# The state sums of a tile's two chunks in two runs, with the first chunk's outputs ahead of them

**Profiler page.** The page is one execution under the profiler, slowest core; times in us unless marked ns, Lnnn a source line. Parts: engine busy times, 40 slices in busy tenths (PEclk is TensorE's granted clock), DMA queues, the critical chain, the costliest instruction groups (busy, mean ns, idle before and its releaser), DMA issues.

```text
span 959.5 us, 23927 instructions
## 1 busy us (share of the span) xinstructions
PE 905.5 (94%) x10467; PEld 742.0 (77%) x10467; DVE 559.0 (58%) x749; ACT 331.5 (35%) x551; POOL 197.5 (21%) x179
## 2 busy tenths in 40 slices
PE   5799899969996999799899999999999999999998
PEld 3688778858785887587778888888888888888887
DVE  7888647734773576357534455555555555555553
ACT  6853543434343424342444441121221211211212
POOL 6762405411350144023303450000000000000000
PEclk7799999999999999999999999999999999999999
DMA  8551243034103411240118010010010100100000
GB/s 271 168 181 68 57 124 110 3 79 144 68 13 68 143 69 40 43 141 2 25 48 305 1 66 1 1 66 0 0 66 0 63 2 0 66 0 0 33 1 33
DMA packets 25433, 61.64 MB, mean 64 GB/s; under 512 B 3424, under 2 KB 11616, under 8 KB 22816
## 3 DMA queue, kind: packets, MB, share of 16 engines
q1 hardware_dynamic: 25136, 59.59, 20.5%
q10 hardware_dynamic: 208, 0.72, 0.3%
HBM read 46.15 MB, written 9.44 MB: 58 GB/s over the span
## 4 chain that ended last, share of the span: by engine, by line
PE 87%; DVE 4%; issue 4%; SPq 2%; DMA 2%; ACT 1%; POOL 0%; DVEq 0%; POOLq 0%
PE ph L873 26%; PE ph L823 14%; PE acc L882 13%; PE acc L883 12%; PE acc L886 12%; PE ps L651 4%; SPq L500 2%; PE ps L739 2%; DVE prob L1189 1%; PE ps L805 1%; DMA kT<-trees 1%; DVE trees L1322 1%; DMA q_early<-q 1%; ACT g L1092 1%; PE py L805 1%
## 5 line engine op out<-in xcount | busy, mean ns | idle before, releaser
L1111 ACT ACTIVATE g_hi<-g 128x512 fp32r<-128x512 f32 x192 | 121.2, 631 | 431.2 <-PE acc L886 338.4
L1392 DVE TENSOR_TENSOR g_lo<-g,g_hi 128x512 fp32r<-128x512 f32 x192 | 143.9, 750 | 190.2 <-ACT g_hi L1111 189.9
L882 PE MATMUL acc<-g_hi,w_lo 128*128 128x512 f32 x576 | 227.0, 394 | 1.0 <-issue 0.9
L873 PE MATMUL ph<-x_hi,w_hi 128*128 128x512 f32 x576 | 226.3, 393 | 0.0
L873 PE MATMUL ph<-x_lo,w_hi 128*128 128x512 f32 x576 | 225.6, 392 | 0.0
L883 PE MATMUL acc<-g_hi,w_hi 128*128 128x512 f32 x576 | 224.3, 389 | 0.0
L886 PE MATMUL acc<-g_lo,w_hi 128*128 128x512 f32 x576 | 224.2, 389 | 0.0
L823 PE MATMUL ph<-x_hi,w_lo 128*128 128x512 f32 (+1 forms) x579 | 168.5, 400 | 2.7 <-DVE w_lo L1356 2.5
L882 PEld LDWEIGHTS acc<-g_hi,w_lo 128*128 128x128 f32 x576 | 108.1, 188 | 26.1 <-issue 2.8
L823 PEld LDWEIGHTS ph<-x_hi,w_lo 128*128 128x128 f32 x579 | 107.8, 191 | 26.1 <-DVE w_lo L1356 3.0
L873 PEld LDWEIGHTS ph<-x_hi,w_hi 128*128 128x128 f32 x576 | 109.7, 190 | 23.5
(11 more groups left out here) (153 smaller groups left out, 629.5 us busy)
## 6 DMA issues: line engine op xcount, KB each, us to landing
a_t<-alpha SPq DMA_DIRECT2D x5, 1024.0 KB, 7.4
k_t<-k SPq DMA_DIRECT2D x5, 1024.0 KB, 5.3
v_s<-v SPq DMA_DIRECT2D x10, 512.0 KB, 5.8
kT<-trees SPq DMA_DIRECT2D x72, 64.0 KB, 2.0
x<-x_out SPq DMA_DIRECT2D x6, 768.0 KB, 9.6
trees<-x SPq DMA_DIRECT2D x6, 768.0 KB, 5.1
q_w<-q SPq DMA_DIRECT2D x10, 384.0 KB, 5.8
out<-prob SPq DMA_DIRECT2D x5, 768.0 KB, 3.8
```

The lines of the kernel that those rows point to most:

```text
L873: mm = pe.matmul(ph[:, f % 2, :], w_hi[:, f, kt * 128:(kt + 1) * 128], x[:, kt, :], start=False, stop=(x is x_lo and kt == KT - 1))
L882: pe.matmul(acc[:, m, :], w_lo[:, f, part], g_hi[:, f % 2, :], start=(f == 0), stop=False)
L1111: act.activation(g_hi[:, f % 2, :], g[:, f % 2, :], ACT.Copy).then_inc(g_hi_made, 1)
L1392: dve.tensor_tensor(g_lo[:, f % 2, :], g[:, f % 2, :], g_hi[:, f % 2, :].bitcast(F32), ALU.subtract).then_inc(g_lo_made, 1)
```

**Old kernel.**

- median of 3 runs: 964.71 us (963.77 to 967.8)
- the profiled execution, its own time: 961.22 us
- its span in the profile: 959.5 us
- PE (TensorE matmul) busy: 905.5 us, 94% of the span
- PEld (TensorE weight load) busy: 742.0 us, 77%
- DVE (VectorE) busy: 559.0 us, 58%
- ACT (ScalarE) busy: 331.5 us, 35%
- POOL (GpSimd) busy: 197.5 us, 21%
- mean granted TensorE clock: 0.977
- share of PE in the chain that ended last: 87%

**Reference program.**

```python
for t in range(S):
    state = alpha[:, :, t, :, None] * state + np.einsum('bhd,bhe->bhde', k[:, :, t], v[:, :, t])
    y[:, :, t] = np.einsum('bhd,bhde->bhe', q[:, :, t], state)
x = y.transpose(0, 2, 1, 3).reshape(B * S, H * D)
h = x @ w_in1;  x = (h - np.tanh(h)) @ w_out1
h = x @ w_in2;  x = (np.maximum(h, 0.0) + alpha2 * np.minimum(h, 0.0)) @ w_out2
```

**Change tried.** ST is cut in two. The first chunk's sums of a tile run at slot 26 (27 in pass 1), in banks of their own; the second chunk's sums run in the following pass, at slot 1 and so behind a semaphore of their own (`late_st_done`), with their add there too. The state is placed for the first chunk at slot 2 of the pass, and its outputs run at slot 24 (25 in pass 1), ahead of the first chunk's sums, for whose add they no longer wait. The first chunk's decay ("scale") moves to three slots behind the last scores. The second chunk's outputs stay at slot 29 (30 in pass 1). Each add is two instructions instead of four, and no product is cut over two banks. On the DMA queue the second chunk's values are loaded at the start of a pass, and the second half of the turned keys moves right behind the queries, no longer behind the outputs.

```diff
--- before.py
+++ after.py
@@ -48,10 +48,11 @@
 
 E_SLOTS = {1: (3, 7, 13, 16, 19, 21), 2: (3, 7, 12, 15, 18, 20), 3: (3, 7, 12, 15, 18, 20),
            4: (3, 7, 12, 15, 18, 20), 5: (3, 7, 12, 15, 18, 20)}
-ST_AT = {1: 26, 2: 25, 3: 25, 4: 25, 5: 25}
-FIRST_ST = 2
-Y_BEHIND_ST = (2, 4)
-SPLIT_BESIDE = {a: ST_AT[a] + Y_BEHIND_ST[1] for a in ST_AT}
+LATE_ST, FIRST_ST = 1, 2
+Y_AT = {a: (25, 30) if a == 1 else (24, 29) for a in E_SLOTS}
+ST_AT = {a: 27 if a == 1 else 26 for a in E_SLOTS}
+SPLIT_BESIDE = {a: Y_AT[a][1] for a in E_SLOTS}
+
 
 
 def beside(a):
@@ -75,17 +76,20 @@
         if 3 < e <= 6:
             slots[h + 2].append(("mask", e))
     seven, st = E_SLOTS[a][-1], ST_AT[a]
+    if a > 1:
+        slots[LATE_ST] += [("ST", 1), ("add", 1)]
+        slots[LATE_ST + 1].append(("place", 0))
+    else:
+        slots[FIRST_ST + 2].append(("place", 0))
     slots[seven].append(("prepare", 0))
     slots[seven + 1].append(("turn", 0))
     if a < TILES - 1:
         slots[seven + 2].append(("turn", 1))
-    slots[st].append(("ST", 0))
-    if a > 1:
-        slots[st].append(("add", 1))
-    slots[st] += [("place", 0)]
-    slots[st + 1] += [("scale", 0), ("add", 0), ("place", 1)]
-    for chunk, behind in enumerate(Y_BEHIND_ST):
-        slots[st + behind].append(("Y", chunk))
+    slots[seven + 3].append(("scale", 0))
+    slots[st] += [("ST", 0), ("add", 0)]
+    slots[st + 1].append(("place", 1))
+    for chunk in range(2):
+        slots[Y_AT[a][chunk]].append(("Y", chunk))
     if a < TILES - 1:
         slots[-1].append(("scale", 1))
     return slots
@@ -173,20 +177,8 @@
 PLACES, X_PARTS = 3, 3
 
 
-U_ORDER = {1: tuple(range(10, X)) + tuple(range(10)), 0: tuple(range(10)) + tuple(range(X - 1, 9, -1))}
-U_SHARED = U_ORDER[0].index(X - 1)
-U_ADDS = {chunk: [(slice(0, 10), own, slice(0, 480), slice(0, D)), (slice(10, 15), 1, slice(shared, shared + 240), slice(0, D)),
-                  (slice(15, 16), 1, slice(shared + 240, shared + 256), slice(32, D)),
-                  (slice(15, 16), own, slice(480, 512), slice(0, 32))]
-          for chunk, own, shared in ((1, 0, 0), (0, 2, 256))}
-
-
-def u_places(chunk, x):
-
-    for xs, bank, cols, es in U_ADDS[chunk]:
-        if xs.start <= x < xs.stop:
-            width = es.stop - es.start
-            yield bank, cols.start + width * (x - xs.start), es
+U_FIRST = 10
+U_ADDS = [(slice(0, U_FIRST), 0), (slice(U_FIRST, X), 1)]
 
 
 def x_parts(t):
@@ -291,7 +283,7 @@
         lane_left = [[py[:, :], acc[:, 2, :]], [ph[:, 0, :], ph[:, 1, :]]]
 
         Y_BANK = [[ps[:, 0, :], ps[:, 1, :]], [py[:, :], ps[:, 1, :]]]
-        U_BANK = [ps[:, 0, :], ps[:, 1, :], py[:, :]]
+        U_BANK = [[py[:, :], ps[:, 0, :]], [py[:, :], ps[:, 1, :]]]
         KT_BANK = [ps[:, 0, :], ps[:, 1, :], py[:, :], acc[:, 1, :]]
         LANE_BANK_8 = [[ps[:, 0, :], acc[:, 2, :]], [acc[:, 0, :], ph[:, 1, :]]]
         ST_BANK = [py[:, :], ps[:, 1, :]]
@@ -354,7 +346,7 @@
         y_done, y_chunk, x_made = sem("y_done"), sem("y_chunk"), sem("x_made")
         kT_done, kT_read = sem("kT_done"), sem("kT_read")
         turned, ld_kT = [sem(f"turned{c}") for c in range(2)], [sem(f"ld_kT{c}") for c in range(2)]
-        st_done, first_sums, first_state_made = sem("st_done"), sem("first_sums"), sem("first_state_made")
+        st_done, late_st_done, first_state_made = sem("st_done"), sem("late_st_done"), sem("first_state_made")
 
         state_scaled, state_added = [sem(f"state_scaled{c}") for c in range(2)], [sem(f"state_added{c}") for c in range(2)]
         state_placed = sem("state_placed")
@@ -428,7 +420,7 @@
             if a == 1:
                 eng.wait_ge(first_state_made, 2 * LANES)
             else:
-                eng.wait_ge(state_added[1], len(U_ADDS[1]) * (a - 1))
+                eng.wait_ge(state_added[1], len(U_ADDS) * (a - 1))
 
         def part_of_x(t, chunk):
 
@@ -541,6 +533,8 @@
             def loads_beside(a):
 
                 n = a - 1
+                past(sp, late_st_done, n)
+                load_v(1, a)
                 if a < TILES - 1:
                     load_pairs(a + 1)
                     sp.wait_ge(tree_made[LANES], LATER_TREE * n + 2)
@@ -554,12 +548,9 @@
                     sp.wait_ge(q_copied, Q_COPIED * a)
                     sp.wait_ge(q_last, Q_LAST * a)
                     load_q(a + 1)
-                sp.wait_ge(st_done, LANES + a)
-                load_v(1, a)
-                if a < TILES - 1:
-                    sp.wait_ge(y_chunk, 2 * a)
                     sp.wait_ge(turned[1], 2 * a)
                     move_k_turned(1)
+                    sp.wait_ge(st_done, LANES + a)
                     load_k(a + 1)
                     sp.wait_ge(ld_kT[0], MOVES * 16 * a)
                     load_odd(a + 1)
@@ -690,6 +681,7 @@
                         pe.wait_ge(kT_read, B)
                     else:
                         pe.wait_ge(x_made, 2 * n)
+                        pe.wait_ge(state_added[0], len(U_ADDS) * n)
                     pe.wait_ge(ld_k[LANES], 16 * (n + 1))
                     pe.wait_ge(ld_q[LANES], 32 * (n + 1))
                     group(None, 1, even(q_w))
@@ -699,6 +691,7 @@
                         pe.wait_ge(first_state_made, 2 * LANES)
                     else:
                         pe.wait_ge(x_lo_made, x_parts(n))
+                        pe.wait_ge(state_added[1], len(U_ADDS) * n)
                     pe.wait_ge(k_grown[LANES], K_GROWN * n + K_PARTS)
                     pe.wait_ge(q_begun[LANES], Q_BEGUN * n + 2)
                     pe.wait_ge(swapped[LANES], PLAIN * (n + 1))
@@ -728,7 +721,7 @@
                     pe.wait_ge(q_copied, Q_COPIED * a)
                     pe.wait_ge(placed[LANES], PLACED * a)
                     pe.wait_ge(copied[LANES], LATER_COPIES * a)
-                    pe.wait_ge(state_added[0], len(U_ADDS[0]) * a)
+                    pe.wait_ge(masked[LANES], MASKED * a)
                 else:
                     pe.wait_ge(x_made, 2 * a)
                 pe.wait_ge(ld_v_chunk[chunk], 16 * a)
@@ -784,30 +777,24 @@
                                        start=True, stop=True)
                 mm.then_inc(st_done, 1)
 
-            def state_products(a):
-
-                pe.wait_ge(ld_kT[0], MOVES * 16 * a)
-                past(pe, ld_kT[1], MOVES * 16 * (a - 1))
-                pe.wait_ge(ld_v_chunk[0], 16 * a)
-                pe.wait_ge(copied[LANES], LATER_COPIES * a)
-                pe.wait_ge(masked[LANES], MASKED * a)
-                pe.wait_ge(q_last, Q_LAST * a)
-                for step, pair in enumerate(zip(U_ORDER[0], U_ORDER[1])):
-                    if step == U_SHARED and a > 1:
-                        pe.wait_ge(first_sums, a - 1)
-                    for chunk, x in enumerate(pair):
-                        if chunk == 1 and a == 1:
-                            continue
-                        rows = slice(CHUNK * chunk, CHUNK * chunk + CHUNK)
-                        for bank, first, es in u_places(chunk, x):
-                            for r in range(4):
-                                v_first = VP * x + D * (r // 2)
-                                mm = pe.matmul(U_BANK[bank][32 * r:32 * r + 32, first:first + es.stop - es.start],
-                                               kT[rows, r, 32 * x:32 * x + 32],
-                                               v_s[chunk][rows, v_first + es.start:v_first + es.stop], start=True, stop=True)
-                            if chunk == 1 and x == X - 1 and bank == 1:
-                                mm.then_inc(first_sums, 1)
-                mm.then_inc(st_done, 1)
+            def state_products(chunk, of):
+
+                pe.wait_ge(ld_kT[chunk], MOVES * 16 * of)
+                pe.wait_ge(ld_v_chunk[chunk], 16 * of)
+                if chunk == 0:
+                    pe.wait_ge(q_last, Q_LAST * of)
+                    pe.wait_ge(x_made, 2 * of)
+                else:
+                    pe.wait_ge(x_lo_made, x_parts(of))
+                rows = slice(CHUNK * chunk, CHUNK * chunk + CHUNK)
+                for x in range(X):
+                    bank, first = (0, D * x) if x < U_FIRST else (1, D * (x - U_FIRST))
+                    for r in range(4):
+                        v_first = VP * x + D * (r // 2)
+                        mm = pe.matmul(U_BANK[chunk][bank][32 * r:32 * r + 32, first:first + D],
+                                       kT[rows, r, 32 * x:32 * x + 32], v_s[chunk][rows, v_first:v_first + D],
+                                       start=True, stop=True)
+                mm.then_inc(late_st_done if chunk else st_done, 1)
 
             def busy(count):
 
@@ -847,7 +834,7 @@
                     if what == "ST" and is_tile(a, 0):
                         first_state(i)
                     elif what == "ST":
-                        state_products(a)
+                        state_products(i, a - i)
 
             def layer(h, which, t, i):
                 what, f = LAYER[h]
```

(16 more changed lines are left out.)

**Outcome.** The kernel now needs 4.3% less time.

| | before | after |
|---|---|---|
| median of 4 runs | 966.25 us (963.77 to 971.14) | 925.82 us (924.61 to 926.36) |
| the profiled execution, its own time | 961.22 us | 925.88 us |
| its span | 959.5 us | 924.2 us |
| PE busy | 905.5 us | 899.4 us |

The ratio is 0.9574, 95% interval 0.9532 to 0.9615: 40.4 us faster by the medians. The two profiled executions differ by 35.3 us of span; 29.2 us of that is PE's idle time (54.0 to 24.8 us), 6.1 us its busy time.

What follows compares the result with a forecast made beforehand. TensorE was taken to bound the kernel wherever the change acts. Waits of 29.1 us, low clock 4 and split weights 2 sum to 35 us; less 1.5 given back, about 33.5 us off: 931 us, range 924 to 944.

Steps and rivals of the forecast that it cites:

- The break inside the sums (16.9 us): TensorE's idle time, put down to instruction issue, in the middle of the state sums; 16.9 us in four passes should go.
- the break follows the loads beside it: In the slower case: the break follows queries' and keys' DMA, meets lone sums too, 4.9 us in four passes, 19.6 us.
- the turned keys (5.0 us): TensorE's wait in the passes for the turned keys' DMA; outputs placed first fill that time, removing 5.0 us.
- need no add (7.2 us): TensorE's wait before the first outputs for the state's add; outputs placed first wait for none, removing 7.2 us.
- the 2 us for the split weights: In pass 1, earlier outputs should cover most of the 2.5 us wait for the split weights; 2 us in the sum.
- The low clock: After each idle stretch the clock stands at 0.50 for 2 us; about 1 us a pass, 4 us in all.
- 1.5 us given back: Cost of one more change between small and large matmuls a pass and of the early add and place: 1.5 us.
- The strongest case for slower: Break meets lone sums, 19.6 us; early add and place delay the MLP's chain, 25 us; about 976 us. Slower 0.03.

**Why the prediction was right, and where its sizes were off.**

The prediction said that the change would take about 33.5 us off and end at 931 us (range 924 to 944); the measured median is 925.82 us against 966.25 us. The main cause is what it named: TensorE, busy 94% of the time, stood idle around the state sums in the passes, 29.1 us in three kinds of waits, and all three are gone in the trace after the change.

- **The break inside the sums (16.9 us) would go because each run has 128 records: right, and shown.** The doubled run, 272 matmul records in about 3 us, ran TensorE out of instructions: it stopped after 200 of them, and went on only when an instruction packet had moved, the first one for 480 matmul and weight-load records. With the sums split but everything else in the old order, no break was left in them and the kernel took 945.3 us, 21 us less than before. With the first chunk's sums made twice, so 256 records in one run and none of the old interleaving, breaks of 19.0 us in all came back and the kernel took 961.7 us. The length alone is not the rule, though: with the second chunk's sums made twice instead, three of the four doubled runs broke and one run of 128 broke after 98 records (943.7 us), and with the split in the old order two runs of 128 outputs broke, by 1.0 and 1.5 us. The Trainium skill, "Advanced Engine Details and Errata", section "ISA Cache", says that instructions are held in lines of 16 KB, 256 instructions each, and only two of them. The trace agrees on the size: 73 packets of the instruction queue move 1.20 MB, 16 KB each. An estimate by that page, if each record is one instruction: 128 matmul records with 128 weight loads are one line, and 272 with 272 are more than two. The same section also gives TensorE 128 KB; breaks after 98 to 243 matmul records of a run do not bear out that so much is fetched ahead here.
- **That the break follows the loads beside it, which the prediction took up only in its case for slower: half right.** Loads lengthen a break and don't make it. When the kernel before loaded the next queries behind the sums, the breaks fell from 4.9 to about 2.2 us in passes 2 to 4 and the kernel took 958.4 us, ratio 0.991; the break stayed. The short runs of the changed kernel have no such break although the DMA engines are 99% busy around them: 0.2 us of issue wait in nine runs.
- **Outputs first would hide the turned keys (5.0 us) and need no add (7.2 us): right.** In the new order both are 0. The order as a whole was under-sized: with the old order put back the changed kernel lost 19.5 us, where the two waits and the 2 us for the split weights make 12 to 14. The trace of that kernel has the 5.0 and 6.6 us, 1.0 us more wait for the split weights, 2.5 us of new issue breaks inside the outputs, which then followed the sums more closely, 1.6 us more issue wait at the scores, and 4.6 us more busy time of TensorE, with 3.4 us at half clock in three passes.
- **The low clock was put at 1 us a pass and 4 us in all: mis-sized.** One 2 us window was read, of a stretch that lasts 3.4 us and stands in all five passes, pass 1 too: 17 us at half clock, at most 8.5 us. TensorE's busy time fell by 6.1 us net, and after the change the granted clock in the passes is 1.00 throughout.
- **2 us in pass 1 from hiding the wait for the split weights: too much.** That wait went from 2.5 to 1.5 us; pass 1 also lost its 3.4 us at half clock, which is counted above.
- **1.5 us given back for more switching and the early add and place: about right.** Issue waits before scores are 2.1 us where there was 1.0, and the first large matmul behind a run of small ones takes 0.43 us instead of 0.23, with one such run more in four passes, 0.8 us; the early add and place hold nothing up.
- **From the profile to the medians.** The profiled spans differ by 35.3 us, which the forecast sum of 33.5 us meets within 2 us. In part that is luck: the low clock was taken too small, and the wait in pass 1 too large by 1 us. The other 5 us come from the before side: its profiled execution took 961.22 us, its median is 966.25 us. What its slower executions lose, no trace here shows.

The strongest case for slower, breaks that meet the short runs as well and an MLP held up by the early add and place, did not occur in the changed kernel: 0.2 us of issue wait is left at its sums. Its first half is not empty, since runs of 128 did break in two of the other kernels, by 1.0 to 1.5 us and not by 4.9.

**What to carry to other kernels.**

Small matmuls use up instructions faster than they are brought in: of seventeen runs of 256 to 272 matmul records (in the kernel before, with the queries later, and with the first or the second sums twice) one went through whole, and the nine runs of 128 in the changed kernel lost 0.2 us together. The 128 are no limit to rely on: runs of that length broke in two of the experiments, after 34 to 99 records. So cut long runs and put large matmuls between the pieces, and look in the trace for "issue" waits inside a run and for the instruction queue's packets beside them; here a large load sent for just ahead of such a run doubled the break (4.9 against 2.2 us). Where a consumer needs only older state, let it run first, and the waits for the newer data are hidden by its work; count the low clock behind each idle stretch as part of its price.

**What the runs showed of the hardware.**

- TensorE goes on 2.2 to 3.4 us after an instruction packet starts to move: packet within 202.0 to 202.5 us and next matmul at 205.36 in the kernel before; within 203.0 to 203.5 and at 205.67 us with the queries loaded later.
- Instruction fetches share the 16 DMA engines with data: the fetch needed at 200.45 us moved only when the queries' 768 KB were nearly through. With the queries sent later it moved within 0.3 us of TensorE's running dry at 203.23 us.
- An idle stretch has a second price. In the kernel before the clock fell to 0.50 for 3.4 us in every pass, behind 2.2 to 4.9 us of idle time. In the kernel that made its first sums twice it stood at 0.50 for 6.8 us in four passes, in pass 2 from 212.2 to 219.0 us, although TensorE had run again from 214.36 us. The length of the idle stretch alone does not tell whether the clock falls: in the split kernel with the old order it fell in pass 2, about 2 us behind an idle stretch of 1.3 us, and not in pass 3, behind one of the same length.
- Instructions come in packets of 16 KB (73 of them, 1.20 MB), and TensorE can be out of them in the middle of a run of small matmuls: in the kernel before after 200 matmul records of 272 in four passes, in the others after 34 to 243.
